# Moving the next batch's softmax exponents and what hangs on them one step later in a fused attention and mixture-of-experts kernel

## The diff under test

The exponent of a, the exponent of E2, the sums, GpSimd's division by them, the first part of G for the next batch, the turn of E2, its copy, and the copy, turn and low part of a are each done one step later (steps 10 to 15 in place of 9 to 14). The scores, their copy, the maxima and GpSimd's subtraction of the maxima stay in steps 8 and 9. One VectorE split of w_out in the first tile moves from step 9 to step 10. At the end of the program GpSimd waits for the gathers before the last scatter, and ScalarE, not GpSimd, waits until the scatters have landed.

```diff
--- before.py
+++ after.py
@@ -60,7 +60,7 @@
 
     POOL_CHUNKS = (0, 1, 2, 3, 5, 7)
     POOL_AT = {2: 2, 4: 3, 6: 5, 8: 7}
-    DVE_AT = {5: 4, 9: 6}
+    DVE_AT = {5: 4, 10: 6}
 
     STAGED_IN = (0, 1, 2, 3, 0, 1, 0, 1)
     DVE_CHUNKS = [n for n in range(WCH) if n not in POOL_CHUNKS]
@@ -315,6 +315,7 @@
         tile_done = sem("tile_done")
         y_scaled = sem("y_scaled")
         scattered = sem("scattered")
+        rows_stored = sem("rows_stored")
 
         def expert_chunk_at(e, i):
             return w_experts[ds(e, 1), i * P:(i + 1) * P, :].rearrange("o p n -> (o p) n")
@@ -560,7 +561,7 @@
                 if t + 1 < B:
                     if f == 9:
                         shift(t + 1)
-                    if f == 11:
+                    if f == 12:
                         normalize(t + 1)
                 if f in (2, 3) and 2 <= t < B:
                     enter(t - 2, range(2 * (f - 2), 2 * (f - 2) + 2))
@@ -600,9 +601,8 @@
             with pool.Fori(MINT, CAPT) as j:
                 with pool.If(j < last + 1):
                     expert_tile(j)
+            pool.wait_ge(gathered, (last + (1 + AHEAD - FIRST)) * 16)
             scatter(last)
-            pool.wait_ge(gathered, (last + (1 + AHEAD - FIRST)) * 16)
-            pool.wait_ge(scattered, (last + 1) * 16)
 
         @block.scalar
         def _(act):
@@ -779,15 +779,15 @@
                 if t + 1 < B:
                     if f == 8:
                         copy_scores(t + 1)
-                    elif f == 9:
+                    elif f == 10:
                         exp_states(t + 1)
-                    elif f == 10:
+                    elif f == 11:
                         exp_tokens(t + 1)
-                    elif f == 11:
+                    elif f == 12:
                         make_G_hi(t + 1, 0)
-                    elif f == 13:
+                    elif f == 14:
                         make_A_hi(t + 1)
-                    elif f == 14:
+                    elif f == 15:
                         copy_E2(t + 1)
                 if t == B:
                     if f == 2:
@@ -837,6 +837,8 @@
                     expert_tile(j)
             load_put(last)
             y_scale(last)
+            act.wait_ge(scattered, (last + 1) * 16)
+            act.sem_inc(rows_stored, 1)
 
         @block.vector
         def _(dve):
@@ -1090,14 +1092,14 @@
                         max_states(t + 1)
                     elif f == 9:
                         max_tokens(t + 1)
-                    elif f == 10:
+                    elif f == 11:
                         sum_states(t + 1)
-                    elif f == 11:
+                    elif f == 12:
                         make_G_lo(t + 1, 0)
                         sum_tokens(t + 1)
-                    elif f == 12:
+                    elif f == 13:
                         turn_back(t + 1)
-                    elif f == 13:
+                    elif f == 14:
                         make_A_lo(t + 1)
                 if t == EARLY and f == 10:
                     choose_order()
```

## The program it belongs to

```python
# attention, for each of 8 batches and 8 heads: x is 512 x 64, state is 32 x 64
a  = softmax(x @ state.T / 8)       # rows of 32
a2 = softmax(state @ x.T / 8)       # rows of 512
attn_out = concat(a @ state, a2 @ x)
# dense layer, 4608 tokens of 512, hidden 2048
h = attn_out @ w_in
x = (h - tanh(h)) @ w_out
# eight experts, top 1, hidden 1024
e = argmax(x @ w_gate)
out = gate_w * (relu(x @ w1[e]) @ w2[e])
```

## Baseline

| | before |
|---|---|
| median of 3 runs | 1194.22 us |
| profiled execution | 1194.62 us, span 1192.9 us |
| TensorE matmul busy | 1153.9 us (97%) |
| VectorE busy | 706.9 us (59%) |
| ScalarE busy | 648.6 us (54%) |
| GpSimd busy | 517.6 us (43%) |
| granted TensorE clock | 1.00 from 80 to 700 us, 0.99 behind that |

### One profiled run, no edit

One profiled execution on the slowest core, in us unless ns is written; L12 is line 12 of the kernel. 1 busy time (PEld: TensorE's weight loads), 2 busy tenths in 40 slices (PEclk: granted clock), 3 DMA queues, 4 the chain that ended last, 5 costly groups with the idle time before them and its releaser, 6 DMA issues.

```text
span 1192.9 us, 19892 instructions
## 1 busy us (share of the span) xinstructions
PE 1153.9 (97%) x6508; PEld 917.2 (77%) x6509; DVE 706.9 (59%) x952; ACT 648.6 (54%) x1138; POOL 517.6 (43%) x381
## 2 busy tenths in 40 slices
PE   5899999999999999999999999999999999999995
PEld 4577777777777777777778877888888888888884
DVE  3888888888887888888885776000606050482300
ACT  2777676676776767757665643333333333333331
POOL 3353243334443334433424345444545454655543
PEclk8999999999999999999999999999999999999998
DMA  9120300303003030030110425111524242463111
GB/s 334 53 77 1 109 1 10 101 1 109 1 1 109 1 84 26 1 107 1 37 54 2 142 98 187 42 44 44 158 70 143 70 142 79 138 209 99 48 44 34
DMA packets 54399, 89.71 MB, mean 75 GB/s; under 512 B 16832, under 2 KB 34882, under 8 KB 53316
## 3 DMA queue, kind: packets, MB, share of 16 engines
q1 hardware_dynamic: 35140, 68.76, 18.1%
q0 software_dynamic: 7568, 20.03, 5.1%
q10 hardware_dynamic: 11632, 0.15, 0.5%
HBM read 70.21 MB, written 20.02 MB: 76 GB/s over the span
## 4 chain that ended last, share of the span: by engine, by line
PE 87%; DVE 3%; DMA 2%; POOL 2%; ACT 2%; issue 2%; SPq 1%; ACTq 0%; DVEq 0%; POOLq 0%
PE ps L1175 82%; PE ps L1427 3%; DVE u L1027 1%; PE ps L1245 1%; POOL xx L505 1%; DMA wg<-in_w_gate 1%; POOL g_lo L580 1%; DVE u L1029 1%; DVE u L1024 1%; PE ps L1195 1%; DMA Araw<-x_rows,take 1%; ACT u L669 1%; ACT u L666 0%; SPq L376 0%; ACT big L670 0%
## 5 line engine op out<-in xcount | busy, mean ns | idle before, releaser
L1175 PE MATMUL ps<-W,A 128*128 (+1 forms) x1872 | 448.3, 395 | 1.9 <-ACT A L714 1.3
L1175 PEld LDWEIGHTS ps<-W,A 128*128 128x128 f32 x1872 | 345.5, 188 | 73.1 <-issue 2.6
L580 POOL TENSOR_TENSOR g_lo<-u,g_hi 128x512 fp32r<-128x512 f32 (+1 forms) x144 | 178.6, 1240 | 395.8 <-ACT g_hi L676 233.2
L1175 PE MATMUL ps<-g_hi,wout 128*128 128x512 f32 x1024 | 337.6, 391 | 0.0
L1175 PE MATMUL ps<-A,G 128*128 128x512 f32 x768 | 207.5, 406 | 16.7 <-DMA wg<-in_w_gate 8.7
L1175 PEld LDWEIGHTS ps<-g_hi,wout 128*128 128x128 f32 x1024 | 192.2, 188 | 40.7
L1027 DVE COPY_PREDICATED u<-big,th 128x512 f32<-128x512 uint8 (+1 forms) x144 | 203.0, 1410 | 21.5 <-DVE u L1024 13.6
L1175 PEld LDWEIGHTS ps<-A,G 128*128 128x128 f32 x768 | 140.4, 191 | 79.6 <-issue 34.6
L1175 PE MATMUL ps<-g_lo,wout 128*128 128x512 f32 x512 | 199.2, 389 | 0.0
L1013 DVE CAST W<-xn 128x1024 fp32r<-128x1024 f32 x28 | 20.4, 728 | 268.6 <-PE ps L1175 268.4
L666 ACT ACTIVATE u<-ps 128x512 f32<-128x512 f32 (+1 forms) x144 | 82.8, 575 | 140.5 <-PE ps L1175 80.2
(11 more groups left out here) (180 smaller groups left out, 1161.7 us busy)
## 6 DMA issues: line engine op xcount, KB each, us to landing
xn<-in_w_experts SPq DMA_DIRECT2D x32, 512.0 KB, 3.6
xr<-in_x_cols SPq DMA_DIRECT2D x16, 512.0 KB, 4.6
xn<-in_x_rows SPq DMA_DIRECT2D x8, 1024.0 KB, 7.4
x_rows<-xr SPq DMA_DIRECT2D x32, 256.0 KB, 3.8
sp<-in_w_experts SPq DMA_DIRECT2D x16, 512.0 KB, 3.8
xr<-in_w_experts SPq DMA_DIRECT2D x16, 512.0 KB, 3.4
win<-in_w_in SPq DMA_DIRECT2D x4, 1024.0 KB, 12.2
Araw<-in_w_out SPq DMA_DIRECT2D x6, 512.0 KB, 4.8
```

What stands on the lines that cost most here:

```text
L580: nc.gpsimd.tensor_tensor(g_lo[:, c % GR, 0:n], u[:, c % 2, 0:n], g_hi[:, c % GR, 0:n], ALU.subtract).then_inc(g_lo_made, 1)
L1175: return nc.tensor.matmul(o, l, r, start=start, stop=stop)
```

## Forecast, written ahead of the run

The prediction took TensorE to set the pace in the dense stage, busy for 97% of the span. Its terms summed as 1194.2 - 6.3 (hand-overs) - 0.5 (end) = 1187.4 us, range 1185.0 to 1190.4 us.

## Timing with the edit

Run time went down by 0.8%.

| | before | after |
|---|---|---|
| median | 1194.92 us (4 runs, 1194.12 to 1197.6) | 1185.89 us (4 runs, 1184.91 to 1187.93) |
| profiled execution | 1194.62 us, span 1192.9 us | 1184.91 us, span 1183.2 us |
| TensorE matmul busy | 1153.9 us | 1151.8 us |

The kernel is faster: the ratio of the times is 0.992, with a 95% interval from 0.9901 to 0.9939, which is 9.6 us; the medians lie 9.0 us apart. The predicted time was 1187.4 us, its range 1185.0 to 1190.4 us.

A forecast was written before the change was run, and what follows sets the result against it.

The forecast's parts named there:

- Seven waits of 0.9 us, 6.3 us: Dense stage, seven softmax hand-overs: TensorE's wait for g before step 12's first product goes, 7 x 0.9 = 6.3 us.
- The other pieces cost TensorE what they did, one step later: Dense stage: G's first part and the turn of E2 cost TensorE the same, one step later; no gain or loss counted.
- A_lo, the low part of the next tile's attention weights, would fit by 0.7 us: Tile's end: A_lo, behind the g of step 14, ends about 328.9, against the next tile's first product due at 329.6.
- The way to a slower kernel: Tile's end: g stays late, A_lo ends at 330.74, TensorE stands 1.1 us per tile, 8 us; about 1197 us; slower 0.04.
- The end, 0.5 us and at most 2: Program's end: another engine waits for the last scatter's landing, GpSimd can finish meanwhile; 0.5 us counted, at most 2, unpriced.
- the forecast of 6.8 us: Whole kernel: the predicted gain, made of 6.3 us in the seven hand-overs and 0.5 us at the end.

## Looking back

### Why the prediction was right

The main cause of the outcome is one wait of ScalarE. In step 9 it stood 3.80 us for GpSimd's subtraction of the maxima before it could do the exponent of a, the following tanh and g were late by that, and TensorE stood 0.87 us for that g in each of the seven tiles that prepare the next batch's softmax (the hand-overs). With the exponent behind the next tanh these seven waits are gone (8.0 us in 10 waits became 1.8 in 3), and a tile takes 75.28 us, not 76.28. With the rest of the change in place but the exponent put back in step 9, the 3.80 us on ScalarE returned, TensorE stood 1.87 us in each hand-over, and the kernel took 1209.01 us; the kernel before took 1195.09 us beside it, and the change brought 1194.92 to 1185.89 us.

**Seven waits of 0.9 us, 6.3 us.** The mechanism was right, the size a little small. From the trace the seven hand-overs brought 6.9 us, 0.99 us each (the turn of sread, a transpose once in each tile, came in the last full tile at 583.48 and not 590.34, though in the first it came 0.07 us later). The order of the pieces was foreseen to a tenth: the tanh was to begin at 304.4 and began at 301.54 in a tile that now starts 2.89 us earlier, which is 304.43. The wait row says 0.87; the gap between the start of the first part of G for the next batch and the first product behind it says more: 1.96 us before (311.11 to 313.07), 1.02 after (312.29 to 313.31). By the Trainium skill, Perfetto Trace Analysis, section "Per-engine timelines", the ends of TensorE's instructions are estimated by the profiler and not observed. The trace agrees in so far as G's first part, 1.09 us long in both, ends by its row at 313.38 in the kernel after, 0.07 us behind the start of the next product; the idle time that is printed before is short of the difference of the starts, 0.94 us, by as much.

**The other pieces cost TensorE what they did, one step later.** That is true (G's first part is 1.09 us and the turn of E2 0.87 us in the chain, before and after), and it left out what the other engines' pieces were moved for. With the exponent of a and what hangs on it moved but G and E2 left, the kernel took 1193.98 us, 1.9 us under before by the ratio, and a tile was as long as before: VectorE then sums a, makes the low part of G and sums E2 in one step, the g of the next step is late, and the next tile's A_lo ends at 330.29 us for a first product that was due at 329.68. The seven waits had moved from step 12 to the seam of the tiles. With just VectorE's low part of G and the sum of E2 a step later as well it was 1187.95 us, 7.6 us under before. So the exponent is what gains, and the spreading of VectorE's pieces is what keeps it.

**A_lo, the low part of the next tile's attention weights, would fit by 0.7 us.** It fits by 1.0 us (ended 325.62, wanted at 326.61). The way to a slower kernel, that the lateness stays and A_lo misses its product, did not come to pass here. Its last step, A_lo late for its product, is what the kernel without VectorE's move shows, 0.72 us long, but there the lateness comes from three VectorE pieces in one step and not from ScalarE's stand.

**The end, 0.5 us and at most 2.** The term was mis-sized. From the end of the last scatter's issue to the span's end it took 9.1 us with GpSimd waiting for the scatter (1183.80 to 1192.9 before; 9.1 in each of the three other kernels with that end) and 7.2 to 7.3 us with ScalarE waiting (three kernels): 1.8 to 1.9 us. Alone this end brought a ratio of 0.9984, 1.9 us. No row of the trace before priced it. The scatter lands 2.7 us after the start of its issue in all seven kernels, so the gain lies behind the landing; that fits the thought that GpSimd finishes meanwhile, but no row shows what GpSimd does in that time. Which of the two edits there does it, the waiting engine or the order of GpSimd's gather wait and scatter, was not tried.

**The sum.** By the two traces, 9.7 us of span: 6.9 in the hand-overs, 1.8 at the end, and 1.0 between 601 and 1175 us of the kernel after, in the expert stage, which the change doesn't touch. There a tile took 12.29 us before and 12.25 after (98.3 and 98.0 us for eight), in 33 or so tiles 1.3 us, some of it lost again. The period was 12.29 too in the kernel with the new end alone and in the one with VectorE's pieces left, and 12.25 in the four others, which all make G's low part in step 12. Why is open. With 6.9 and 1.8 the medians' 9.0 us are met within their spread, which is 3.0 to 3.5 us in either kernel. By the traces the forecast of 6.8 us was short by 0.6 in the hand-overs and 1.3 at the end, and had no term for the 1.0 of the expert stage. All three errors go one way: the median came in 0.9 us above the lower bound of the range, and the profiled execution, 1184.91 us, lies just below it. That the range held is in part luck.

### What to carry to other kernels

An engine that serves both a tight per-step loop and side work should come to a side piece only when its input is surely there: a wait there was paid by the loop, two steps later and on another engine. When a chain of side pieces is moved, lay out each engine's pieces step by step and look for a step that now holds two of them; the last link before the seam is where the gain is lost, and a wait on two semaphores may stand there as "issue". The end of a program has a price of its own: here the engine that waits for the last DMA was changed together with the order of another wait, for 1.8 to 1.9 us, and such an end can be tried by itself.

### What the runs showed of the hardware

- A stand of TensorE of 1.87 us was followed in four of seven hand-overs by a lower granted clock (0.63 over the 4.6 us behind each of the four, 1.00 behind the other three) and cost 1.6 us more there; the seven stands of 0.87 us in the kernel before were each followed by 1.00 over 4.6 us. A wait twice as long thus cost more than twice: 2.2 or 3.8 us a tile (77.44 or 79.04 us against 75.28), where 0.87 us cost 0.99.
- The time from the end of the last scatter's issue to the end of the span was the same to 0.1 us in each kernel with the same end: 9.1 us with GpSimd waiting, 7.2 to 7.3 us with ScalarE waiting and GpSimd's gather wait ahead of the scatter. The landing, 2.7 us after the start of the issue, was the same in all.
